# Attention side work in an MLP pipeline: prepare one step later, diagonal and mask ahead of the activation

**Profile.** The page is one execution under the profiler, slowest core; times in us unless marked ns, Lnnn a source line. Parts: engine busy times, 40 slices in busy tenths (PEclk is TensorE's granted clock), DMA queues, the critical chain, the costliest instruction groups (busy, mean ns, idle before and its releaser), DMA issues.

```text
span 922.4 us, 14843 instructions
## 1 busy us (share of the span) xinstructions
PE 882.0 (96%) x5820; PEld 728.0 (79%) x5820; DVE 601.8 (65%) x787; ACT 452.2 (49%) x852; POOL 495.0 (54%) x371
## 2 busy tenths in 40 slices
PE   5776999999999999999999999999999999999998
PEld 4765878778788887888888878888888888888886
DVE  6385764664566466454346568778788787787775
ACT  3343322231322323132123477777777777777775
POOL 5442553544445354433234776666666666666665
PEclk8798999999999999999999999999999999999999
DMA  6443111120131112111211200000000000000000
GB/s 254 159 159 127 63 54 53 54 78 30 54 106 54 53 54 75 33 54 54 103 35 69 68 1 1 12 23 1 35 1 1 35 0 1 36 1 1 34 1 35
DMA packets 12166, 47.55 MB, mean 52 GB/s; under 512 B 1472, under 2 KB 1600, under 8 KB 12096
## 3 DMA queue, kind: packets, MB, share of 16 engines
q1 hardware_dynamic: 12096, 46.60, 14.2%
HBM read 41.88 MB, written 4.72 MB: 51 GB/s over the span
## 4 chain that ended last, share of the span: by engine, by line
PE 76%; DVE 7%; POOL 5%; ACT 5%; DMA 5%; issue 2%; ACTq 0%; SPq 0%; DVEq 0%; POOLq 0%
PE acc L553 12%; PE acc L554 12%; PE acc L555 12%; PE hid L553 8%; PE hid L555 8%; PE hid L554 8%; PE sc L553 3%; PE sc L554 3%; PE sc L555 3%; DMA x2T<-in_nat 3%; ACT area L399 3%; DVE area L774 2%; DVE g_f L808 1%; DMA area<-in_nat 1%; DVE g_f L806 1%
## 5 line engine op out<-in xcount | busy, mean ns | idle before, releaser
L331 POOL TENSOR_TENSOR g_l<-g_f,g_h 128x512 fp32r<-128x512 f32 x96 | 135.7, 1415 | 165.1 <-ACT g_h L413 165.1
L553 PE MATMUL acc<-g_h,wout_h 128*128 128x512 f32 x564 | 222.8, 395 | 0.6 <-POOL g_l L347 0.5
L554 PE MATMUL acc<-g_l,wout_h 128*128 128x512 f32 x564 | 220.0, 390 | 0.0
L555 PE MATMUL acc<-g_h,wout_l 128*128 128x512 f32 x564 | 219.9, 390 | 0.0
L413 ACT ACTIVATE g_h<-g_f 128x512 fp32r<-128x512 f32 x96 | 60.6, 631 | 324.6 <-DVE g_f L808 318.1
L342 POOL TENSOR_TENSOR area<-area 128x512 f32<-128x512 f32 x96 | 125.8, 1310 | 103.8 <-ACT area L431 103.8
L553 PE MATMUL hid<-x_h,win_h 128*128 128x512 f32 x432 | 168.3, 390 | 1.2 <-DVE g_f L806 1.2
L555 PE MATMUL hid<-x_h,win_l 128*128 128x512 f32 x432 | 168.1, 389 | 0.0
L554 PE MATMUL hid<-x_l,win_h 128*128 128x512 f32 x432 | 168.1, 389 | 0.0
L806 DVE TENSOR_SCALAR g_f<-hid 128x512 f32<-128x512 f32 x96 | 66.0, 688 | 149.4 <-PE hid L555 146.9
L347 POOL TENSOR_TENSOR g_l<-g_f,g_h 128x512 fp32r<-128x512 f32 x96 | 128.4, 1337 | 33.1 <-ACT g_h L446 33.1
(11 more groups left out here) (108 smaller groups left out, 1165.8 us busy)
## 6 DMA issues: line engine op xcount, KB each, us to landing
x2T<-in_nat SPq DMA_DIRECT2D x13, 672.0 KB, 5.7
area<-in_nat SPq DMA_DIRECT2D x11, 672.0 KB, 5.5
x2T<-in_tt SPq DMA_DIRECT2D x12, 512.0 KB, 3.6
area<-in_tt SPq DMA_DIRECT2D x11, 512.0 KB, 3.5
out<-x2T SPq DMA_DIRECT2D x18, 256.0 KB, 2.2
x2T<-in_win SPq DMA_DIRECT2D x4, 768.0 KB, 7.1
x2T<-in_wout SPq DMA_DIRECT2D x4, 768.0 KB, 5.1
area<-in_win SPq DMA_DIRECT2D x4, 768.0 KB, 4.4
```

Source lines behind the costliest of these rows:

```text
L331: pool.tensor_tensor(g_l[:, m % 4, :], g_f[:, m % 2, :], g_h[:, m % 4, :].bitcast(F32), ALU.subtract).then_inc(s_gl1, 1)
L553: pe.matmul(dst, wh, xh, start=first, stop=False)
L554: pe.matmul(dst, wh, xl, start=False, stop=False)
L555: return pe.matmul(dst, wl, xh, start=False, stop=last)
```

**Old kernel.**

- time, median of 3 runs: 924.5 us (924.22 to 927.66)
- profiled execution: 924.22 us, its span 922.4 us
- TensorE matmul busy: 882.0 us (96%)
- VectorE busy: 601.8 us (65%)
- ScalarE busy: 452.2 us (49%)
- GpSimd busy: 495.0 us (54%)
- chain that ended last: TensorE 76%, VectorE 7%, GpSimd 5%, ScalarE 5%, DMA 5%

**Computes.**

```python
for t in range(S):
    cur = einsum('bhd,bhe->bhde', u * kt, vt)
    y[:, :, t] = einsum('bhd,bhde->bhe', rt, state + cur)
    state = w[None, :, :, None] * state + einsum('bhd,bhe->bhde', kt, vt)
x = y.transpose(0, 2, 1, 3).reshape(B * S, H * D)
h = x @ w_in;  r = maximum(h, 0);  x2 = (r * r) @ w_out
h = x2 @ w_in2;  g = h - tanh(h);  out = g @ w_out2
```

**Change tried.**

`prepare_at` gives its tile one step later (two steps after a slot, no longer one): the products on GpSimd and the decay and bonus on VectorE move to the step just before the slot that uses them. On ScalarE the diagonal of T+1 moves from the step before the slot into the slot, ahead of `hi1`. On VectorE the mask of T+1 moves ahead of `act1` in the slot. TensorE's order and the loads' order stay.

```diff
@@ -210,16 +210,12 @@
         def update_at(i, n):
             return slot_at(i, n - 1)
 
-        def diagonal_at(i, n):
-            T = slot_at(i, n + 1)
-            return T + 1 if T is not None and T + 1 < TILES else None
-
         def decay_k_at(i, n):
             return slot_at(i, n + 1)
 
         def prepare_at(i, n):
 
-            T = slot_at(i, n - 1)
+            T = slot_at(i, n - 2)
             if i == 0 and n == 0:
                 return TPB + 1
             return T + 2 if T is not None and T + 2 < TILES else None
@@ -502,16 +498,15 @@
             for i in range(BLOCKS):
                 for n in range(FT):
                     m = FT * i + n
+                    T = slot_at(i, n)
                     if m == 0:
                         diagonal(TPB)
+                    if T is not None and T + 1 < TILES:
+                        diagonal(T + 1)
                     if m + LAG < STEPS:
                         hi1(m + LAG)
-                    T = slot_at(i, n)
                     if T is not None:
                         x_high(T)
-                    T = diagonal_at(i, n)
-                    if T is not None:
-                        diagonal(T)
                     if i == 0 and n in SPLIT1_AT:
                         split_hi(0, SPLIT1_AT[n])
                     if i == BLOCKS - 1 and n in SPLIT2_AT:
@@ -891,10 +886,10 @@
                     if T is not None:
                         update_state(T)
                     T = slot_at(i, n)
+                    if T is not None and T + 1 < TILES:
+                        mask(T + 1)
                     if m + LAG < STEPS:
                         act1(m + LAG)
-                    if T is not None and T + 1 < TILES:
-                        mask(T + 1)
                     if m == 0:
                         mask(TPB)
                     if T is not None:
```

**After the run.** Change in run time: +0.77%.

| | before | after |
|---|---|---|
| time, median | 925.02 us (924.22 to 927.66, 4 runs) | 932.72 us (932.05 to 933.0, 4 runs) |
| ratio | | 1.0077 (95% interval 1.0058 to 1.0095) |
| span of the profiled execution | 922.4 us | 931.0 us |
| TensorE matmul busy | 882.0 us | 884.2 us |
| VectorE, ScalarE, GpSimd busy | 601.8, 452.2, 495.0 us | 597.7, 452.9, 491.4 us |

The change made the kernel 0.8% slower. VectorE and GpSimd are even a little less busy, so the time did not go into their work; TensorE's 2.2 us more are the same matmuls at a lower clock, as shown further down. These are two lines of the waits of TensorE in the whole kernel after (who waited, for whom; us in total, times, longest), and then the busy time of the engines by stretch (PE, PEld, DVE, ACT, POOL, granted clock, DMA share, GB/s).

The account below looks back on a forecast made before the run. TensorE bounds the kernel; stalls of 11 x 2.5 + 1 + 0.6, some 29 us, against 16.1 before, with about 1 us of clock dip regained, give +12 us: 936 us, range 922 to 946.

Parts of the forecast that it names:

- The bound: Whole kernel: TensorE busy 105.66 to 108.91 of every 110 us; main hole the 16.1 us wait for the mask before key_value.
- The mechanism: Steady slots: decay_k, two products, square and decay queue from about 262.5 to 267.6 us; bonus, diagonal, mask end near 272.1.
- The slots at step 1 of a block: Slots at step 1 of a block: they keep an early bonus and lose nothing.
- The size of the steady stall: Steady slots, before key_value: TensorE ready near 269.6 us, mask near 272.1, so a stall of about 2.5 us, counted 11 times.
- Two engines, one at a time: TENSOR_TENSOR on GpSimd and VectorE seem to exclude each other: decay took 2.04 us instead of 1.23 beside the product.
- The slot of tile 5: Second slot of the first block: mask starts near 80.2 us, and the 7.72 us stall shrinks to about 1.
- the 1 us of clock regained: About 1 us of clock dip regained, taken off the forecast stalls.
- The sum: Waits before key_value: 11 x 2.5 + 1 + 0.6, some 29 us, against 16.1; with the clock dip regained, +12 us.
- The way to the other side: Engines interleave better, early bonus: stalls of about 0.5 us, 8 us in all, about 916 us; chance of faster 0.17.

**Why the prediction was right, and which terms were off.**

**The main cause.** Moving the products, the decay and the bonus of a tile into the step just ahead of the slot that uses them made the kernel slower: 932.72 us against 925.02 us. With this move alone it took 933.36 us; with only this move taken back it took 924.93 us, the same as before (ratio 0.9990 to 1.0013). In the nine steady slots (tiles 9 to 11, 13 to 15, 17 to 19) TensorE's wait for the mask ahead of key_value grew from 4.8 us (6 waits) to 12.8 us (9 waits of 1.42), so by 8.0 us where the whole span grew by 8.6: key_value of tile 8 came 1.1 us later than before, that of tile 19, the last, 8.5 us.

**The bound: right, but not complete.** The prediction held that TensorE bounds the kernel and summed only its wait before key_value. The change added no work, and VectorE and GpSimd became slightly less busy while the kernel got slower. But a wait of the score (3.2 us) and a lower clock (about 2 us) were outside that sum.

**The mechanism: right.** The prediction was that decay_k (the scaling of k on GpSimd), two products, the activation's square and the decay would queue up in one step, that the bonus would come late, and that diagonal and mask would carry the lateness on to TensorE. In a steady slot of the changed kernel, whose step begins at 268.28 us, the five run from 265.77 to 270.28 us, then bonus, diagonal (270.78, 2.44 us), mask (273.32, 1.29 us), and key_value at 274.67 with 1.42 us of idle. Taking a part out of the queue shows it: with the products alone put back early the steady stall was 0.80 us in the mean, with the decay alone put back early 0.77 us. Neither part alone sets the stall. The slots at step 1 of a block (tiles 8, 12, 16) were forecast to lose nothing, and their key_value matmuls have no wait in either kernel.

**The size of the steady stall: too large.** I wrote 2.5 us, measured 1.42. The queue took 4.5 us and not the 4.95 of the sum, since each operation waits only for the rest of the one that holds it. Bonus, diagonal and mask together took some 0.2 us less than I put down. Another 0.3 us is a misreading: I took TensorE as ready for key_value at 269.6 us, from a stall of 0.31 us that is one of the weight loads. The matmuls of that slot of the kernel before have no idle time at all, so TensorE was ready at 269.9, 5.0 us into the step, and so it was in the changed kernel:

```profile
264.92 0.39 PE L553 MATMUL hid<-x_h,win_h 128*128 128x512 f32 x1
...
269.92 0.55 PE L613 MATMUL sc<-x2T 128*32 128x48 f32 x32
```

The queue began 2.5 us ahead of the step, as forecast (2.4); the rest is rounding. Nine times 1.1 us is about 10 us of overcount.

**Two engines, one at a time: borne out by durations, and in part by a run.** The decay takes 1.21 us alone and 2.04 us when a product is in progress: in a steady slot of the changed kernel it starts at 268.24, the product ends at 269.20 and the decay at 270.28, 1.08 us later. The page "SBUF — State Buffer" of the Trainium skill, section "Who interferes with whom", says that a VectorE instruction with two inputs in SBUF contends with a GpSimd instruction that reads SBUF, for a port that one of them holds for its whole instruction. The trace agrees, but for a small overlap (1.08 us and not 1.21 behind the product). With the products alone put back VectorE's list stays that of the changed kernel, where the bonus began 1.0 us after the second product had ended and so did not wait for it; yet the stall was 0.62 us shorter, so that much of the 1.42 us is what the late products cost VectorE. How much of the rest is contention with decay_k stays open: no run took that away.

**The first block: the sum missed a wait.** The slot of tile 5 was put at a stall of 1 us and had 3.62 (7.72 before). The prediction had the mask near 80.2 us, and it came at 83.00, since bonus and diagonal were late there as well. That gain needs both parts: the late preparation alone left 6.55 us, the moved diagonal and mask alone 7.73. In the slot of tile 6 key_value waited 1.51 us, where its matmuls had not waited before. What the prediction did not have at all is what happened in the slot of tile 7. There a weight split on VectorE (113.58 us, 2.56 us long) and the late queue behind it made the score itself wait 3.16 us for its decay, and the granted clock fell to 0.50 in that wait: from that score to the point where key_value was ready took 4.99 us against 2.82 before, 2.2 us more. The 2.00 us that key_value had waited there before went away. Nor was the 1 us of clock regained that the prediction counted on: behind tile 5's stall some 3 us of matmuls ran at 0.50 in both kernels, after 7.72 us of waiting (88.5 to about 91.6 us) and after 3.62 (84.3 to about 87.7). So key_value of tile 7 came 1.06 us later than before, although that of tile 5 had come 4.15 us earlier, and key_value of tile 19 came 8.51 us later.

**The sum.** The prediction had 29 us of stalls against 16.1, less 1 us of clock, so +12 us. The measured change was 19.5 us of waits for the mask against 16.1, 3.2 us for the score, and about 2 us of slower clock (TensorE's busy time rose from 882.0 to 884.2 us): 8.6 us of span. So the direction came out by the mechanism that was forecast, but that the size is as near as 8 to 12 is partly luck: 10 us too much in the steady slots stood against some 6 us that were missed in the first block.

**The way to the other side.** It asked for a bonus that ends early in the step, so that stalls of 0.5 us remain. In the steady slots of the changed kernel the bonus ended 2.5 us into the step. Only with the products or the decay put back early did the stalls come near that, 0.8 us, and even then the time was 923.64 us at best, with an interval that still holds no change.

**What to carry to other kernels.**

Look at the chain that a late preparation feeds and count back from where the bound engine is ready: here bonus, diagonal and mask need about 4.4 us, and TensorE is ready 5.0 us into the step, so a bonus that starts later than about 0.5 us into it is seen as a stall (it started 1.92 us in, and the stall was 1.42). Work that waits for a load and holds up others looks badly placed, but a later place has to be checked for what else runs there: two engines that contend make a queue of their own. Read a wait from the instruction that does the work: the weight loads' 0.31 us was no stall of the matmuls. When a change moves several things, undo them one at a time: here two of the three moves, made without the third, did nothing measurable to the time.

**What the runs showed of the hardware that was not expected.**

TensorE stood still for 3.16 us (116.38 to 119.54) before the score of tile 8; at about 118.4 us its granted clock went from 1.00 to 0.50. This is the changed kernel from 110 to 130 us, and the same stretch of the kernel before:

```profile
110.00:130.00 20.00, 16.84 (x154) 14.06 (x153) 12.41 (x16) 6.10 (x13) 9.58 (x6) 0.83 0.17 62
```
```profile
110.00:130.00 20.00, 18.00 (x170) 14.75 (x169) 14.77 (x19) 6.06 (x14) 11.98 (x8) 1.00 0.21 69
```

The mean clock there was 0.83 against 1.00. The same 16 score matmuls took 2.08 us and not 1.16, 1.8 times as long, near the ratio of the two levels, 2.4 and 1.2 GHz, and the clock was back at 1.00 at about 125.2 us. In the kernel before, key_value of tile 7 waited 2.00 us in this stretch, and the clock stayed at 1.00. The stalls of 1.42 us, once in each slot, left the clock at 1.00 from 220 to 330 us: they cost their own length and no more.
